# Pairwise one-hots in the inversion, w1 staged first in short units, and a batch counted earlier

### Which function is being tuned?

```python
# B, S, D = 2, 11456, 128; N = B*S = 22912 tokens; E, F = 8, 1024
h = (np.maximum(pos_emb @ w1, 0) @ w2) * np.exp(-0.01 * pos)[:, None]
y = irfft(rfft(x * v, n=2*S, axis=1) * rfft(h, n=2*S, axis=0), n=2*S, axis=1)[:, :S]
x1 = (x * y).reshape(N, D)
# first layer; the second is the same with a sigmoid gate of the chosen expert as one more factor
idx = argmax(x1 @ w_gate, axis=1)
for e in range(E):
    m = idx == e
    out[m] = softmax_weight[m] * (np.maximum(x1[m] @ w1[e], 0) @ w2[e])
```

### What was edited?

The one-hot tiles were laid out as (row or tile, 12 columns); they become (6 pairs of columns, row or tile, 2 columns), with the table of numbers repeated 2 times in place of 12. The products read the same columns at a step of 2 elements in place of 12. In `choose_experts` the count of the fourth batch goes ahead of the last product of logits on TensorE, and its scan and ranks ahead of the last batch's choice on VectorE; ScalarE's copy of its totals goes ahead of the last logits. In the second layer's short units ScalarE and VectorE stage and split the next unit's w1 ahead of the first hidden group, TensorE turns the next unit's tokens ahead of layer 2, and layer 2's groups go one to a slot from the first slot on, where the first slot had none and the second had two. Long units keep their order.

```diff
@@ -50,7 +50,7 @@
 W = D + 2
 NOWHERE = float(1 << 20)
 BATCHES = [(0, 40), (40, 40), (80, 40), (120, 40), (160, 20)]
-COLS = 12
+COLS, SIDE = 12, 2
 
 
 def dft_tables():
@@ -96,7 +96,7 @@
 def invert_tables():
 
 
-    number = np.tile(np.repeat(np.arange(Q), COLS), (P, 1))
+    number = np.tile(np.repeat(np.arange(Q), SIDE), (P, 1))
     mark = (1 + np.arange(N1)[:, None] / N1) * 2.0 ** (np.arange(QA)[None] - QA // 2)
     return {"number": number, "mark": mark}
 
@@ -638,9 +638,10 @@
                                                                                "logits_kept", "logits_turned"))
     w1_parts, w2_whole = weights
 
-    table = sb("itab_s", [P, (Q + 15) * COLS], BF16, stack=early)
-    number = table[:, 0:Q * COLS].rearrange("p (k u) -> p k u", u=COLS)
-    mark = table[:, Q * COLS:Q * COLS + QA]
+    table = sb("itab_s", [P, Q * SIDE + QA], BF16, stack=early)
+    number = table[:, 0:Q * SIDE].rearrange("p (k u) -> p k u", u=SIDE)
+    mark = table[:, Q * SIDE:Q * SIDE + QA]
+    GROUPS = COLS // SIDE
     at = sb("at", [P, 3, 512], stack=early)
     WIDE = MOST // 4 * E
     wide = sb("wide", [P, 2 * WIDE - E], stack=early)
@@ -659,9 +660,9 @@
     three = sb("three", [P, 3, QA], stack=early)
 
     of_all = sb("of_all", [P, QA, E], stack=late)
-    row_one = [sb(f"row_one{r}", [P, P, COLS], BF16, stack=late) for r in range(2)]
-    tile_one = [sb(f"tile_one{r}", [P, Q, COLS], BF16, stack=late) for r in range(2)]
-    row_mark = [sb(f"row_mark{r}", [P, P, COLS], BF16, stack=late) for r in range(2)]
+    row_one = [sb(f"row_one{r}", [P, GROUPS, P, SIDE], BF16, stack=late) for r in range(2)]
+    tile_one = [sb(f"tile_one{r}", [P, GROUPS, Q, SIDE], BF16, stack=late) for r in range(2)]
+    row_mark = [sb(f"row_mark{r}", [P, GROUPS, P, SIDE], BF16, stack=late) for r in range(2)]
     found = sb("found", [P, Q], stack=late)
     found_i = {k: sb(f"found_{k}", [P, Q], I32, stack=late) for k in ("exp", "man")}
     found_f = {k: sb(f"found_{k}", [P, Q], stack=late) for k in ("col", "part", "sum", "second", "some", "row", "far",
@@ -779,14 +780,15 @@
                 for j in range(LAST - 1):
                     if k == GEND[j] + 7:
                         count(j)
+            count(LAST - 1)
             logits(G - 1)
             turn_logits(LAST)
-            count(LAST - 1)
             count(LAST)
             for m in range(STEPS):
                 pe.wait_ge(hot, m + 1)
                 for u in range(COLS):
-                    mm = pe.matmul(bank[:, 2, 0:Q], row_mark[m % 2][:, :, u], tile_one[m % 2][:, :, u],
+                    mm = pe.matmul(bank[:, 2, 0:Q], row_mark[m % 2][:, u // SIDE, :, u % SIDE],
+                                   tile_one[m % 2][:, u // SIDE, :, u % SIDE],
                                    start=m == 0 and u == 0, stop=m == STEPS - 1 and u == COLS - 1)
                 mm.then_inc(used, 1)
 
@@ -832,8 +834,8 @@
                         exps(j)
                     if k == GEND[j] + 8:
                         totals(j)
+            totals(LAST - 1)
             keep_logits(LAST)
-            totals(LAST - 1)
             exps(LAST)
             totals(LAST)
 
@@ -914,8 +916,9 @@
                 ranks(j)
             choose(LAST - 1)
             weigh(LAST - 1)
+            scan(LAST - 1)
+            ranks(LAST - 1)
             choose(LAST)
-            scan(LAST - 1)
             weigh(LAST)
             scan(LAST)
 
@@ -932,7 +935,6 @@
             link(V.tensor_reduce(f180["packed"][:, :], of_all[:, :, :], AX, ALU.add))
             V.tensor_copy(i180["packed_i"][:, :], f180["packed"][:, :]).then_inc(chain, 1)
             done[0] += 1
-            ranks(LAST - 1)
             ranks(LAST)
             V.tensor_scalar(three_i[:, 0, :], i180["packed_i"][:, :], 11, None, ALU.logical_shift_right)
             V.tensor_scalar(three_i[:, 1, :], i180["packed_i"][:, :], 5, 63, ALU.logical_shift_right, ALU.bitwise_and)
@@ -947,20 +949,25 @@
             link(V.scalar_tensor_tensor(v3, x, 0.0, w2, ALU.is_ge, ALU.mult))
             link(V.tensor_tensor(tile_b[:, :], v1, v3, ALU.add))
 
+            def numbers(k):
+                return number[:, 0:k, :].unsqueeze(1).broadcast_to([P, GROUPS, k, SIDE])
+
+            def of_columns(a, cols, k):
+                return a[:, cols].rearrange("p (g u) -> p g u", u=SIDE).unsqueeze(2).broadcast_to([P, GROUPS, k, SIDE])
+
             dve.wait_ge(tables_in, 16)
             dve.wait_ge(rows_out[3], 16)
             for m in range(STEPS):
                 cols = slice(m * COLS, (m + 1) * COLS)
                 wait(dve, used, m - 1)
                 wait(dve, hot, m - 1)
-                V.tensor_tensor(row_one[m % 2][:, :, :], number[:, 0:P, :],
-                                row_b[:, cols].unsqueeze(1).broadcast_to([P, P, COLS]), ALU.is_equal).then_inc(chain, 1)
+                V.tensor_tensor(row_one[m % 2][:, :, :, :], numbers(P), of_columns(row_b, cols, P),
+                                ALU.is_equal).then_inc(chain, 1)
                 done[0] += 1
-                V.tensor_tensor(tile_one[m % 2][:, :, :], number,
-                                tile_b[:, cols].unsqueeze(1).broadcast_to([P, Q, COLS]), ALU.is_equal)
+                V.tensor_tensor(tile_one[m % 2][:, :, :, :], numbers(Q), of_columns(tile_b, cols, Q), ALU.is_equal)
                 dve.wait_ge(chain, done[0])
-                V.tensor_tensor(row_mark[m % 2][:, :, :], row_one[m % 2][:, :, :],
-                                mark[:, cols].unsqueeze(1).broadcast_to([P, P, COLS]), ALU.mult).then_inc(hot, 1)
+                V.tensor_tensor(row_mark[m % 2][:, :, :, :], row_one[m % 2][:, :, :, :], of_columns(mark, cols, P),
+                                ALU.mult).then_inc(hot, 1)
 
             link(past_ends(V, e8, cmp, const))
             link(V.tensor_reduce(ex_f[:, :], cmp[:, :, :], AX, ALU.add))
@@ -1026,6 +1033,14 @@
 def tiles_in_set(m):
 
     return 2 if m == SETS - 1 and SINGLES % 2 else 4
+
+
+def behind(i, g):
+
+    per = groups_of(i - 1) // groups_of(i)
+    if i < QUADS and g < 2:
+        return range(0, 2 * g)
+    return range(g * per, (g + 1) * per)
 
 
 def slots_of(steps):
@@ -1568,12 +1583,11 @@
         for i, g in SLOTS:
             if i < UNITS:
                 layer1(i, g)
-            if 1 <= i <= UNITS and g:
-                per = groups_of(i - 1) // groups_of(i)
-                for k in range(g * per if g > 1 else 0, (g + 1) * per):
-                    layer2(i - 1, k)
             if g == 0 and i + 1 < UNITS:
                 turn(i + 1)
+            if 1 <= i <= UNITS:
+                for k in behind(i, g):
+                    layer2(i - 1, k)
             if g == 1 and 0 <= i - 2 < UNITS:
                 turn_rows(i - 2)
 
@@ -1620,11 +1634,15 @@
         for i, g in SLOTS:
             if g == 0 and 0 <= i - 2 < UNITS:
                 keep_y(i - 2)
+            quad = i < QUADS
+            if g == 0 and not quad and i + 1 < UNITS:
+                stage_w1(i + 1)
             if i < UNITS:
                 keep_hidden(i, g)
             if g == 0 and i + 1 < UNITS:
                 keep_x(i + 1)
-                stage_w1(i + 1)
+                if quad:
+                    stage_w1(i + 1)
             if g == 1 and i < UNITS:
                 stage_w2(i)
 
@@ -1706,11 +1724,13 @@
         keep_x(0)
         for i, g in SLOTS:
             quad = i < QUADS
+            if g == 0 and not quad and i + 1 < UNITS:
+                split_w1(i + 1)
             if i < UNITS:
                 keep_hidden(i, g)
             if g == 1 and i + 1 < UNITS:
                 keep_x(i + 1)
-            if g == (2 if quad else 1) and i + 1 < UNITS:
+            if g == 2 and quad and i + 1 < UNITS:
                 split_w1(i + 1)
             if g == (3 if quad else 2) and i < UNITS:
                 split_w2(i)
```

### What did one profiled run look like?

The page is one execution under the profiler, slowest core; times in us unless marked ns, Lnnn a source line. Parts: engine busy times, 40 slices in busy tenths (PEclk is TensorE's granted clock), DMA queues, the critical chain, the costliest instruction groups (busy, mean ns, idle before and its releaser), DMA issues.

```text
span 2233.8 us, 37641 instructions
## 1 busy us (share of the span) xinstructions
PE 2083.4 (93%) x11012; PEld 1692.0 (76%) x11012; DVE 1646.6 (74%) x3538; ACT 967.9 (43%) x1655; POOL 1317.7 (59%) x1554
## 2 busy tenths in 40 slices
PE   7999999999999896799999999988399999999986
PEld 5888888888888642388888888877378888888886
DVE  4788888888888467577777777766567777777775
ACT  2111111111111160266766766766266666666664
POOL 1999999999999520346676666644313333333332
PEclk9999999999999995599999999999799999999999
DMA  3111111111111252111111111112701111111110
GB/s 105 44 50 50 52 50 50 50 50 50 50 50 53 101 196 93 27 28 42 44 41 43 42 41 42 37 31 31 207 21 42 46 46 45 46 46 45 34 37 18
DMA packets 96260, 121.36 MB, mean 54 GB/s; under 512 B 14942, under 2 KB 83554, under 8 KB 95362
## 3 DMA queue, kind: packets, MB, share of 16 engines
q1 hardware_dynamic: 75330, 82.22, 12.5%
q0 software_dynamic: 18624, 36.51, 5.6%
q10 hardware_dynamic: 2176, 1.07, 0.2%
HBM read 82.92 MB, written 38.71 MB: 54 GB/s over the span
## 4 chain that ended last, share of the span: by engine, by line
PE 52%; issue 2%; DVE 1%; SPq 1%; ACT 1%; DMA 1%; POOL 0%; ACTq 0%; DVEq 0%; POOLq 0%
PE bank L1524 8%; PE bank L1526 8%; PE bank L1525 8%; PE bank L1189 8%; PE bank L1191 7%; PE bank L1190 7%; PE bank L1227 2%; PE bank L1184 1%; PE bank L1519 1%; PE bank L1561 1%; SPq L1141 1%; DVE w2s L1348 0%; ACT ht L1279 0%; DMA w_next<-w2b 0%; PE bank L1237 0%
## 5 line engine op out<-in xcount | busy, mean ns | idle before, releaser
L1507 POOL DMA_INDIRECT out<-orow,xg_b x194 | 192.0, 990 | 429.9 <-DVE orow L1670 378.4
L1342 DVE SCALAR_TENSOR_TENSOR ht<-bank,ht 128x512 fp32r<-128x512 f32 x388 | 267.2, 689 | 172.0 <-ACT ht L1279 167.3
L1649 DVE SCALAR_TENSOR_TENSOR ht<-bank,ht 128x512 fp32r<-128x512 f32 x388 | 259.1, 685 | 159.3 <-ACT ht L1601 153.3
L1601 ACT ACTIVATE ht<-bank 128x512 fp32r<-128x512 f32 x388 | 229.8, 600 | 225.6 <-PE bank L1526 224.5
L1152 POOL DMA_INDIRECT xg_a<-token_rows,pick x194 | 222.5, 1147 | 167.7 <-issue 167.4
L1162 POOL DMA_INDIRECT regions<-srow,place_a x194 | 193.1, 995 | 203.6 <-DVE place_a L1433 158.5
L1279 ACT ACTIVATE ht<-bank 128x512 fp32r<-128x512 f32 x388 | 231.2, 597 | 185.4 <-PE bank L1191 182.0
L344 ACT ACTIVATE uparts<-us 128x540 fp32r<-128x540 f32 x64 | 41.9, 654 | 589.5 <-PE bank L373 492.2
L436 DVE TENSOR_TENSOR tmp<-bank,consts 90x512 f32<-90x512 f32 (+1 forms) x320 | 197.8, 618 | 50.4 <-POOL yb L520 37.5
L519 POOL TENSOR_TENSOR side<-tmp 90x256 f32<-90x256 f32 (+1 forms) x320 | 212.6, 664 | 18.2 <-DVE tmp L438 13.7
L520 POOL TENSOR_TENSOR side<-tmp 90x256 f32<-90x256 f32 (+1 forms) x320 | 213.4, 667 | 0.0
(11 more groups left out here) (235 smaller groups left out, 5429.2 us busy)
## 6 DMA issues: line engine op xcount, KB each, us to landing
us<-xc SPq DMA_DIRECT2D x64, 180.0 KB, 2.4
vs<-vc SPq DMA_DIRECT2D x64, 180.0 KB, 2.3
xe<-xc SPq DMA_DIRECT2D x64, 180.0 KB, 2.3
xg_b<-regions SPq DMA_DIRECT2D x41, 260.0 KB, 2.8
token_rows<-big SPq DMA_DIRECT2D x3, 2580.0 KB, 8.2
w_parts<-w1a SPq DMA_DIRECT2D x8, 512.0 KB, 7.4
w_whole<-w2a SPq DMA_DIRECT2D x8, 512.0 KB, 7.9
w_next<-w1b SPq DMA_DIRECT2D x8, 512.0 KB, 9.8
```

What stands on the lines that cost most here:

```text
L1342: V.scalar_tensor_tensor(ht[:, 1, cols], bank[:, g % 4, :], 0.0, ht[:, 0, cols].bitcast(F32), ALU.max, ALU.subtract).then_inc(hid_lo, 1)
L1601: nc.scalar.activation(ht[:, 0, 512 * g:512 * g + 512], bank[:, g % 4, :], ACT.Relu).then_inc(hid_hi, 1)
L1649: V.scalar_tensor_tensor(ht[:, 1, cols], bank[:, g % 4, :], 0.0, ht[:, 0, cols].bitcast(F32), ALU.max, ALU.subtract).then_inc(hid_lo, 1)
```

### How long did it take before?

| | |
|---|---|
| median of 3 runs | 2236.65 us (2235.94 to 2238.89) |
| the profiled execution's own time | 2235.61 us |
| its span | 2233.8 us |
| busy: TensorE, VectorE, ScalarE, GpSimd | 2083.4, 1646.6, 967.9, 1317.7 us |

### What was predicted before the run?

The prediction took TensorE's strided products to bound the inversion, VectorE idling before the last batch, and TensorE waiting for w1 in short units. Savings of 16 + 1 + 8 = 25 us off 2236.65 gave 2212 us, range 2204 to 2226.

### What happened to the run time?

Faster: a run takes 1.1% less time than it did.

The changed kernel takes 2212.74 us (median of 4 runs, 2211.54 to 2214.16) against 2236.81 for the kernel before beside it: a ratio of 0.9891, 95% interval 0.9874 to 0.9908. The profiled execution took 2211.84 us, with a span of 2210.0 us in place of 2233.8.

The account below looks back on a forecast made before the run.

Parts of the forecast that it names:

- The pace of a product: Inversion: contiguous 16-bit products, 0.13 us for 320 columns at full clock, scale to 0.16 us for 196 at half clock.
- The inversion's term: Inversion's 15 steps: with operands 4 bytes apart VectorE becomes the bound at 3.1 to 3.2 us a step; about 16 us saved.
- The fourth batch's term: Before the last batch: the fourth batch's scan and ranks fill VectorE's 2.40 us idle gap, part returns; 1 us saved.
- The short units' term: Second layer's short units: staging w1 earlier ends TensorE's 11.5 us wait, but w2's split then ends last; 8 us saved.
- The strongest way to the other side: Inversion: two-element rows push one-hots off the packed rate, 6.2 us a step, 30 us more, about 2258 us; slower 0.09.

### Why was the prediction right?

The forecast was 2212 us and the measurement 2212.74. The direction and the mechanisms were right. That the sum of 25 us came so near to the measured 24.1 is in part luck, since three terms missed in both directions: one was 2.7 us too small, the two others together 3.7 us too large.

- **The main cause.** In the inversion, TensorE set the pace: it read the moving operand, the one-hots of the tiles, at a step of 24 bytes, and products of 196 columns followed each other every 0.351 us. At a step of 4 bytes they follow every 0.16 us, and VectorE's work became the bound, at 3.03 us a step in place of 4.21. With the one-hots laid out in groups of twelve again, and nothing else put back, the kernel took 2230.86 us, so the layout is worth 18.1 us of the 24.1. With only the moving operand in pairs it took 2212.80 us, with only the weights in pairs 2230.28 us: the weights' step has no part worth naming.
- **The pace of a product** was scaled from contiguous products: 0.13 us for 320 columns at full clock gave 0.16 us for 196 at half clock. It measured 0.16 us: twelve products take 2.14 us, in which the record of the last is 0.37 us and the twelve starts lie 0.16 us apart. So at a step of 4 bytes the moving operand costs no more than a contiguous one. TensorE then idles 0.89 us in each step of VectorE's.
- **The inversion's term was too small**: 15 steps times 1.05 us, about 16 us, against 18.67 between the traces. The bound of 3.1 to 3.2 us a step came from the step's 4.21 us less the 1.09 us of wait, 3.12 us; without a wait the next step begins before the record of the last operation has ended, and a step takes 3.03 us. The first two steps of the kernel before, which waited for nothing, already lie 3.04 us apart. Only 13 of the 15 steps had waited, since the two buffers let the first two run: they give 13 x 1.18 = 15.3 us, and 0.3 more since the first of the waits was longer than the others. The other 3.0 us is the end of the chain, which the sum left out: from the start of the last step to the copy of the result went 8.38 us (910.00 to 918.38), and now go 5.35 us (893.08 to 898.43), because the last products are quicker and TensorE is no longer behind with those before them.
- **The fourth batch's term was too large**: for its count, scan and ranks, moved ahead of the last batch, 1 us was forecast and 0.1 us measured. VectorE's 2.40 us of idle time ahead of the last batch did shrink, to 1.58 us. But the scan that moved into it had filled the wait for the last batch's counts; without it VectorE waits 0.26 us there and 0.19 us further on. From the end of the fourth batch's gate weights to the first one-hot went 20.54 us and now go 20.43 us. No run had that part by itself; the old layout put back alone costs 18.1 us and the old order of the short units alone 5.5, which together leave 0.5 us of the 24.1 for it and all else.
- **The short units' term was too large**: for staging w1 earlier in the second layer's short units 8 us were forecast, 5.25 us measured from the traces and 5.5 us with the old order put back alone (2218.24 us). The step named was right: the wait for w1 ahead of a unit's first product, 11.5 us in 13 waits, is gone. The split of w2 does end last then, as forecast, but of the 11.5 us only 3.5 had been allowed for it, and new waits of 6.6 us came: 5.1 us in 12 waits for the split, and 1.5 us in four others. (A thirteenth wait for it, the last unit's 1.3 us, was there before.) With that split moved one slot earlier the waits for it fell to 1.1 us and the time to 2208.67 us, so the term's shortfall is the place of the split and not the engines' load.
- **The strongest way to the other side did not come.** It was that rows of two elements would make VectorE's one-hots slower, 6.2 us a step. They kept the packed rate: the one-hot of 1,536 elements took 958 ns before and takes 949 ns, 0.62 ns an element against the 1.15 ns of the fp32 operation that the forecast feared. The Trainium skill, Vector Engine (DVE) Microarchitecture Reference, section "5.1 Performance modes", gives the packed mode to 16-bit operands at an innermost step of one with more than one element in the innermost dimension, which rows of two are; the trace agrees.

### What carries over to other kernels?

Where a matmul reads its moving operand at a step, compare its pace with that of a contiguous product in the same trace, scaled by columns and granted clock; a product that takes well over the scaled time is the sign (here 0.35 us against 0.16), and a layout in pairs can remove it while VectorE keeps its packed rate. Take the pace from the starts of the products, since their records overlap. When a loop's bound falls, count the steps that really waited and add the drain behind the last one. When work is moved into a gap, look at which gap it filled until then, and at what will end last in the new order.

### What did the runs show of the hardware?

At the half clock (granted clock 0.50), bf16 products of 196 columns follow each other every 0.16 us with the moving operand at a step of 4 bytes, 0.264 us at 12 and 0.351 us at 24. The weights' step showed hardly any such cost: with the weights alone at 24 bytes twelve products took 2.18 us, against 2.14 us with weights at 4. The record of a load, 161 ns there, was 140 ns with both operands at 4 bytes and 145 ns with both at 24. The Trainium skill, SBUF — State Buffer, section "Door 1: The DMA port swizzle", puts the free step for bf16 at 8 elements; here a step of 6 elements, 12 bytes, already took 1.6 times as long. Where between 4 and 12 bytes the cost begins was not tried.
